# Transposes and values one unit behind the scores, and eight first weight chunks with buffers of their own

**Profiler page.** The page is one execution under the profiler, slowest core; times in us unless marked ns, Lnnn a source line. Parts: engine busy times, 40 slices in busy tenths (PEclk is TensorE's granted clock), DMA queues, the critical chain, the costliest instruction groups (busy, mean ns, idle before and its releaser), DMA issues.

```text
span 342.6 us, 6268 instructions
## 1 busy us (share of the span) xinstructions
PE 330.4 (96%) x2524; PEld 298.6 (87%) x2524; DVE 176.9 (52%) x257; ACT 158.9 (46%) x426; POOL 118.2 (35%) x130
## 2 busy tenths in 40 slices
PE   5789799999999999999999999999999999999997
PEld 4457687888888999999999999999999988888886
DVE  2465244444548747998453442699999981000000
ACT  3596467755744665200012223888898752010101
POOL 1674345433504888775337974000000000000000
PEclk9699899999999999999999999999999999999999
DMA  7986546651213000020002222101210001101111
GB/s 220 275 302 206 184 125 199 203 156 49 53 43 107 3 2 0 33 61 32 2 0 63 62 61 63 31 33 31 61 34 0 0 2 61 61 33 61 55 39 62
DMA packets 10893, 26.26 MB, mean 77 GB/s; under 512 B 1512, under 2 KB 1776, under 8 KB 10864
## 3 DMA queue, kind: packets, MB, share of 16 engines
q1 hardware_dynamic: 10856, 25.85, 24.5%
q10 hardware_dynamic: 8, 0.01, 0.0%
HBM read 22.70 MB, written 3.15 MB: 75 GB/s over the span
## 4 chain that ended last, share of the span: by engine, by line
PE 89%; POOL 5%; issue 3%; DMA 2%; SPq 0%; DVE 0%; ACT 0%; POOLq 0%
PE psum L419 82%; PE psum L521 3%; POOL a_sb L1007 2%; DMA qk_sb<-qk 2%; PE psum L490 2%; PE psum L507 2%; POOL wu_r L362 1%; POOL wv_r L362 1%; PE psum L477 1%; SPq L376 0%; ACT ob L976 0%; SPq L391 0%; SPq L375 0%; DVE wv_r L353 0%; DVE rinv L636 0%
## 5 line engine op out<-in xcount | busy, mean ns | idle before, releaser
L419 PE MATMUL psum<-y_r,i_hi 128*128 128x384 f32 x256 | 64.9, 334 | 0.0
L419 PE MATMUL psum<-sg_r,vn_r 128*128 128x384 f32 x288 | 50.1, 334 | 0.0
L419 PEld LDWEIGHTS psum<-sg_r,vn_r 128*128 128x128 f32 x288 | 49.9, 188 | 0.0
L419 PEld LDWEIGHTS psum<-y_r,i_hi 128*128 128x128 f32 x256 | 46.2, 188 | 0.0
L419 PE MATMUL psum<-y_r,i_lo 128*128 128x384 f32 x128 | 42.8, 334 | 0.0
L419 PE MATMUL psum<-x_r,wu_r 128*128 128x384 f32 x192 | 37.3, 346 | 2.5 <-POOL wu_r L362 2.0
L925 ACT ACTIVATE y_r<-yw 128x384 fp32r<-128x384 f32 x16 | 8.4, 526 | 61.6 <-DVE yw L735 61.6
L419 PEld LDWEIGHTS psum<-x_r,wu_r 128*128 128x128 f32 x192 | 33.2, 190 | 4.3 <-POOL wu_r L362 2.3
L419 PE MATMUL psum<-wv_r,x_r 128*128 128x512 f32 x144 | 36.7, 404 | 0.1
L1007 POOL TENSOR_TENSOR a_sb<-a_sb,rinv 128x384 f32<-128x384 f32 x24 | 19.9, 851 | 39.5 <-DVE rinv L636 39.5
L419 PE MATMUL psum<-gated_r,wo_r 128*128 128x384 f32 x192 | 33.4, 334 | 0.0
(11 more groups left out here) (89 smaller groups left out, 558.3 us busy)
## 6 DMA issues: line engine op xcount, KB each, us to landing
raw<-weights SPq DMA_DIRECT2D x37, 256.0 KB, 2.7
qk_sb<-qk SPq DMA_DIRECT2D x11, 640.0 KB, 5.5
v_sb<-v_win SPq DMA_DIRECT2D x12, 384.0 KB, 3.8
result<-ob SPq DMA_DIRECT2D x11, 256.0 KB, 2.0
qk_sb<-qk SPq DMA_DIRECT2D x2, 320.0 KB, 3.2
b_bc<-b_sg SPq DMA_DIRECT2D x1, 384.0 KB, 3.5
result<-ob SPq DMA_DIRECT2D x2, 128.0 KB, 1.7
mask_in<-masks ACTq DMA_DIRECT2D x1, 6.5 KB
```

Source lines behind the costliest of these rows:

```text
L419: last = nc.tensor.matmul(psum[0:m, bank, 0:n], stat(a, t), mov(b, t), start=(t == 0 and i == 0), stop=(t == tiles - 1 and i == 2))
```

**Timings so far.**

| what | us |
|---|---|
| median of 3 runs (lowest to highest) | 344.88 (344.76 to 346.81) |
| span of the profiled execution | 342.6 |
| TensorE busy | 330.4 (96%) |
| VectorE, ScalarE, GpSimd busy | 176.9, 158.9, 118.2 |
| scores of one unit in the middle (53.18 us on), with the mask's matmuls ahead | 0.89 + 0.34 |
| transposes of one unit, values of one unit | 0.65, 1.15 |
| v tile, u tile | 3.02, 2.35 |
| from the end of a unit's scores to its row sums on ScalarE (54.07 to 59.76) | 5.7 |
| reciprocal on VectorE, normalising on GpSimd | 0.19, 1.61 |
| copy of the transposed rows, one of the two parts of x | 1.2, 0.69 |
| high part of a chunk on VectorE, on ScalarE; low part on GpSimd | 0.4, 0.6; 1.3 |
| statistics of a tile to the next instruction (118.50 to 119.33); GELU of a v tile | 0.83; 0.6 |
| filler matmuls, at 11.21 us: 8 | 2.96 |

**Task.**

```python
# attention: 2 batches, 8 heads, 768 positions, head size 64
for c in range(nc):                       # chunks of 32 queries, context 16 left, 8 right
    k_full = concatenate([mem_k, k[l_start:r_end]])
    scores = scale * matmul(q_c, k_full.T)
    a = exp(scores - max(scores)); a = a / (sum(a) + 1e-09)
    out[c] = matmul(a, v_full)
# first layer: x is [2, 768, 512]
h = gelu(x @ w_in)
u, v = h[..., :512], h[..., 512:]
v_n = (v - mu) / sqrt(var + 1e-06) * g_ln
v_s = einsum('ts,bsd->btd', w_sg, v_n) + b_sg
x = x + (u * v_s) @ w_out
# second layer
h = relu(x @ w_in)
h = h * sigmoid(conv3(h, conv_w))
out = h @ w_out
```

**Modification.** The transposes and values of a unit move one step forward, and with them the tiles, the parts of x and the evictions. The first eight weight chunks get raw buffers of their own, in memory that the gate's matrix takes later; from chunk 8 on the three old ones are used. The list of loads and the places of the splits follow. Three filler matmuls are added in step 0 and the others move by a step. The orders of VectorE and ScalarE at the end of the attention are changed as shown.

```diff
--- before.py
+++ after.py
@@ -74,22 +74,22 @@
 F_AT = {what: f for f, what in enumerate(F_ORDER)}
 F_LATE = F_AT["u", 2, 1]
 F_LAST = F_AT["v", 11]
-ATTN_STEPS = NU + 2
+ATTN_STEPS = NU + 1
 
 
 def f_slots(i):
 
-    v = F_AT.get(("v", i - 3)) if 3 <= i < ATTN_STEPS else None
-    u = v - 1 if i >= 5 and v is not None else None
+    v = F_AT.get(("v", i - 2)) if 2 <= i < ATTN_STEPS else None
+    u = v - 1 if i >= 4 and v is not None else None
     return u, v
 
 
 def ring_order():
 
     ring = [("o", 0)]
-    for i in range(3, ATTN_STEPS):
+    for i in range(2, ATTN_STEPS):
         ring += [("f", f) for f in f_slots(i) if f is not None]
-        ring += [("o", i - 2)]
+        ring += [("o", i - 1)]
     return ring + [("f", f) for f in range(F_LATE, F_LAST)]
 
 
@@ -102,8 +102,9 @@
     return 6 + RING_AT["f", f] % 2 if f < F_LAST else (f - F_LAST) % 4
 
 
-SPLIT_AT = {4: 3, 5: 4, 6: 4, 7: 5, 8: 6, 9: 6, 10: 7, 11: 7, 12: 8, 13: 8, 14: 9, 15: 10, 16: 11}
-RAW_SLOT = [j % 3 if j < C_O else j % 2 for j in range(N_CHUNK)]
+SPLIT_AT = {8: 5, 9: 6, 10: 6, 11: 7, 12: 7, 13: 8, 14: 9, 15: 10, 16: 11}
+N_RAW = 3 + C_SG
+RAW_SLOT = [3 + j if j < C_SG else j % 3 if j < C_O else j % 2 for j in range(N_CHUNK)]
 RAW_PREV = [max([k for k in range(j) if RAW_SLOT[k] == RAW_SLOT[j]], default=None) for j in range(N_CHUNK)]
 RAW_TIMES = [RAW_SLOT[:j + 1].count(RAW_SLOT[j]) for j in range(N_CHUNK)]
 
@@ -112,13 +113,13 @@
 
 
     first = [("qk", 0), ("qk", 1), ("chunk", 0), ("chunk", 1), ("v", 0), ("chunk", 2), ("qk", 2), ("chunk", 3),
-             ("v", 1), ("qk", 3), ("chunk", 4), ("chunk", 5)]
+             ("v", 1), ("qk", 3), ("chunk", 4), ("chunk", 5), ("v", 2), ("chunk", 6), ("chunk", 7)]
     events = []
     for p in range(NU):
         events.append((p - QK_RING + 0.3, ("qk", p)))
-        events.append((3.2 if p == 2 else p + 0.9, ("v", p)))
-    for j in range(6, C_O):
-        events.append((SPLIT_AT.get(j - 3, 2) + 0.8, ("chunk", j)))
+        events.append((p - V_RING + 1.9, ("v", p)))
+    for j in range(C_SG, C_O):
+        events.append((SPLIT_AT[j - 3] + 0.8 if j - 3 in SPLIT_AT else 4.1, ("chunk", j)))
     return first + [e[1] for e in sorted(events) if e[1] not in first]
 
 
@@ -193,7 +194,9 @@
                 at("i2_lo", R_3, [P, KT, FF2], F32R)]
         o2_r = [at("o2_hi", R_1, [P, FT, DM], F32R),
                 at("o2_lo", R_3 + 16 * KB, [P, FT, DM], F32R)]
-        raws = [at(f"raw{i}", (R_RAW, R_RAW + 2 * KB, R_BS + 4 * KB)[i], [P, CH], F32) for i in range(3)]
+        R_FIRST = R_3 + 16 * KB
+        raws = [at(f"raw{i}", (R_RAW, R_RAW + 2 * KB, R_BS + 4 * KB)[i] if i < 3 else R_FIRST + 2 * KB * (i - 3),
+                   [P, CH], F32) for i in range(N_RAW)]
         ob = at("ob", R_RAW, [P, 2, DM], F32)
 
 
@@ -280,7 +283,7 @@
         qk_in = [sem(f"qk_in{i}") for i in range(QK_RING)]
         qk_first = sem("qk_first")
         v_in = [sem(f"v_in{i}") for i in range(V_RING)]
-        raw_in = [sem(f"raw_in{i}") for i in range(3)]
+        raw_in = [sem(f"raw_in{i}") for i in range(N_RAW)]
         w_hi = sem("w_hi")
         w_lo = sem("w_lo")
         scored = sem("scored")
@@ -533,20 +536,18 @@
                 u, v = f_slots(i)
                 if i < NU:
                     scores(i)
-                if i == 1:
-                    keep_busy(8)
-                if i == 3:
-                    attend(0)
+                if i <= 1:
+                    keep_busy((3, 8)[i])
                 if u is not None:
                     f_tile(u)
-                if i >= 2:
-                    transposes(i - 2)
-                if i == 2 or i == 3:
+                if i >= 1:
+                    transposes(i - 1)
+                if i == 1 or i == 2:
                     keep_busy(4)
                 if v is not None:
                     f_tile(v)
-                if i >= 3:
-                    attend(i - 2)
+                if i >= 1:
+                    attend(i - 1)
             for f in range(F_LATE, len(F_ORDER)):
                 f_tile(f)
 
@@ -672,29 +673,23 @@
                                         ALU.subtract, ALU.mult).then_inc(vn_ok, 1)
 
             for i in range(NU):
-                if i >= 4:
-                    x_parts(i - 3)
+                if i == 2:
+                    split_hi(dve, 3)
+                if i >= 2:
+                    x_parts(i - 2)
                 take_max(i)
-                if i >= 1:
-                    invert_sum(i - 1)
                 if i <= 1:
                     split_hi(dve, i)
+                if i >= 1:
+                    copy_transposed(i - 1)
                 if i == 1:
                     split_hi(dve, 2)
-                if i == 3:
-                    x_parts(0)
-                if i >= 2:
-                    copy_transposed(i - 2)
-                if i == 2:
-                    split_hi(dve, 3)
-            invert_sum(NU - 1)
-            x_parts(9)
-            copy_transposed(10)
-            statistics(0)
+                invert_sum(i)
             x_parts(10)
             copy_transposed(11)
+            statistics(0)
+            statistics(1)
             normalise(0)
-            statistics(1)
             x_parts(11)
             for i in range(2, B * ST):
                 statistics(i)
@@ -850,35 +845,34 @@
             for i in range(NU):
                 u = f_slots(i)[0]
                 before = f_slots(i - 1)[1]
-                for j in SPLIT_AT:
-                    if SPLIT_AT[j] == i and j < C_SG:
-                        split_hi(act, j)
                 if before is not None:
                     evict(before)
-                if i >= 4:
-                    copy_x(i - 3)
+                if i >= 2:
+                    copy_x(i - 2)
+                if i == 3:
+                    split_hi(act, 6)
                 for j in SPLIT_AT:
-                    if SPLIT_AT[j] == i and j >= C_SG:
+                    if SPLIT_AT[j] == i:
                         split_hi(act, j)
                 set_bias(i)
                 exps(i, 0)
-                if i == 3:
-                    copy_x(0)
                 if u is not None:
                     evict(u)
                 exps(i, 1)
                 guard_sum(i)
-
-
-            evict(F_AT["v", 8])
+                if i == 2:
+                    split_hi(act, 4)
+                    split_hi(act, 5)
+                if i == 3:
+                    split_hi(act, 7)
+
+
+            evict(F_AT["v", 9])
             gelu_v(0)
-            copy_x(9)
-            evict(F_AT["u", 1, 3])
+            copy_x(10)
             gelu_v(1)
-            evict(F_AT["v", 9])
+            vn_hi_part(0)
             gelu_v(2)
-            copy_x(10)
-            vn_hi_part(0)
             evict(F_AT["u", 2, 0])
             gelu_v(3)
             evict(F_AT["v", 10])
@@ -1021,11 +1015,18 @@
                                         ALU.pow).then_inc(rstd_ok, 1)
 
             split_lo(pool, 0)
-            split_lo(pool, 1)
             for i in range(NU):
                 normalise_rows(i)
-                if i <= 1:
-                    split_lo(pool, i + 2)
+                if i == 0:
+                    split_lo(pool, 1)
+                    split_lo(pool, 2)
+                if i == 1:
+                    split_lo(pool, 3)
+                if i == 2:
+                    for j in range(C_U, C_U + 3):
+                        split_lo(pool, j)
+                if i == 3:
+                    split_lo(pool, 7)
                 for j in SPLIT_AT:
                     if SPLIT_AT[j] == i + 1:
                         split_lo(pool, j)
```

**Predicted.** TensorE was taken to bound the kernel, never idle from about 40 us on. A 3.1 us lead at the start less 2.1 us at the handover gave 343.9 us, taken as 343.6 for steadier clocks; range 341.0 to 345.4 us.

**Outcome.** New time over old: 0.9937, so faster.

The changed kernel took 342.0 us (median of 19 runs, 339.26 to 344.45), the kernel before 344.35 us in the same series (340.92 to 346.81). The ratio is 0.9937, with a 95% interval of 0.9918 to 0.9957, so the change saves about 2.2 us (344.35 x 0.0063). Timed again in a second series, it was 343.31 us at a ratio of 0.9968 (0.9938 to 0.9998): a small gain both times.

What follows compares the result with a forecast made beforehand.

Steps and rivals of the forecast that it cites:

- The sum: Whole kernel: -3.1 us at the start plus 2.1 us at the handover gives -1.0, so 343.9 us, taken as 343.6.
- the class (within 1%): Whole kernel: time within 1% of the kernel before, chance 0.74; faster by over 1% 0.22, slower 0.04.
- The handover term: Handover to GELU: u(2,0)'s bank is freed after 5.1 us, v10 covers 3.0, so TensorE waits about 2.1 us.
- The start term: Start, to the values of unit 3: 44.99 - 40.6 - 1.3 gives TensorE a lead of 3.1 us.
- just in time: Start, first u tile: its fourth weight chunk is split at 35.2 us, so the 2.01 us stop goes.
- The first transposes: Start of the kernel: TensorE's first transposes run at about 14.2 us, where they ran at 16.35 before.
- steadier clocks: Start: may gain a little more, so 343.6 us was taken in place of 343.9.
- The middle: Attention loop: transposes come 10.6 us after a unit's scores, its softmax needs 7.5 us, so there is no wait.
- The strongest rival: Attention loop: softmax misses its transposes by 0.5 us or more in eight steps, costing 4 us, 348.5 us; slower by over 1%: 0.04.

**Why the prediction was right, and where its sizes were off.**

**The sum.** The prediction was 343.6 us, a gain near 1 us made of a lead of 3.1 us at the start and a loss of 2.1 us at the handover to the GELU stage, with 341.0 to 345.4 as its range. Measured were 342.0 us and a ratio of 0.9937 (0.9918 to 0.9957), 0.9968 in a repetition. The direction, the class (within 1%) and the two places where time is won and lost are right. The closeness of the sum is in part luck: in one trace of the changed kernel the start won 6.6 us and the handover lost 5.2, in a second trace the start won 3.7 and the handover lost 2.4, and each left a gain of 1.3 to 1.4 us, where about 1.0 was forecast. The forecast had both terms too small, and the two errors cancel.

**The main cause.** The change makes the kernel slightly faster because TensorE has more of its work ready in the first 40 us, where it had idle time, and it gives part of this back at the handover. With each unit's transposes and values one unit behind the scores, and the splits of the weights reordered to suit, TensorE gets its first tile of x @ w_in 1 to 4 us earlier (18.72 to 21.79 us instead of 22.86). From there to the last transposes it takes 76.6 us instead of 79.2, in every trace of a kernel with the whole change: the stop of 2.01 us for the last weight chunk of the first u tile is gone, and so is the lowered clock that followed it (0.81 to 0.85 from 35 to 45 us), which together outweigh the one more set of scores (1.24 us) in that stretch. So the last transposes come at 95.34 to 98.40 us in five traces, against 102.08 and 101.59 in the two traces with the old lag: 3.2 to 6.7 us of lead. The new raw buffers alone do not make it (the kernel before with them: 1.002). The shorter lag, the new orders of the splits and the three added filler matmuls were not tried apart, so which of them brings how much is not shown. Much of the lead is lost in one place, 2.4 us in both traces of the changed kernel, and 5.2 us in the one where the clock falls behind it (24.76 and 27.51 us from the last transposes to the gate's first product, 22.35 before). The values of unit 11 need the bank of tile u(2,0), and ScalarE evicts that tile only behind the high part of the normalised rows 0. With the two evictions that TensorE needs there put ahead of that high part, the wait was gone and the kernel took 338.92 us in four runs, a ratio of 0.9853 (0.9805 to 0.99) to the kernel before. So the order on ScalarE at the handover costs the change about 0.8 to 1.2% (0.9937 or 0.9968 less 0.9853, each difference known to about 0.5%), and what it brings as it stands is 0.3 to 0.6%. The traces give a like figure: the 2.4 us are 0.7%, the 5.2 us with the lowered clock 1.5%.

**The handover term** was 2.1 us: 5.1 us from the end of the last transposes to the eviction of u(2,0), less 3.0 us that the tile v10 covers. Measured were 5.2 us (96.17 to 101.35), 0.15 more to the start of the values, and a wait of 2.38 us, the same in both traces of the changed kernel and in the one with the old three raw buffers. The chain of waits of the changed kernel (start us, duration us) shows the way:

```profile
95.59 0.60 PE psum L510 x16
96.22 1.22 DVE at_sb L644
97.44 0.61 DVE bn L666
98.65 0.58 POOL rstd L1014
99.25 0.56 DVE vw L672
99.86 0.51 issue
100.36 0.61 ACT vw L828
100.98 0.39 ACT u_x L816
101.50 1.98 PE psum L524 x32
```

The copy of the transposed rows, one statistics pass, the reciprocal root on GpSimd, the normalisation, the high part, GELU 2 and the eviction stand in a row. The prediction counted both statistics passes; the second ran beside GpSimd's reciprocal root and was done 0.2 us before it. The forecast left that root out, about 1.0 us from the end of the first statistics to the normalisation, and counted 0.83 us of statistics in its place: one cost stood for another of nearly the same size, so that the term came out close by luck.

**What the term left out** is the clock. In one trace of the changed kernel the granted clock after the 2.38 us without work was 0.50, the lower level of 1.2 GHz, and the values and three tiles behind took 2.7 us longer (1.98 + 8.68 against 1.15 + 6.77). In a second trace of the same kernel the same wait left the clock at 1.00. Over all eight traces the clock fell in two of the four with a wait of 1.83 or 2.38 us there, and in none of the four without one or with filler in it. That fits idleness as the trigger with chance in it, but eight traces do not show it, and the changed kernel with 12 filler matmuls in that gap gained nothing clear of noise over the changed kernel (0.993, 0.9882 to 0.9977), so what the clock costs in the median stays open. The Trainium skill, page "TensorE: Matmul & The Clock Gate", section "Part 1: The HAM clock gate (the "warmup" mystery)", says that the clock has these two levels and that activity releases the lower one, with a transition point that varies from run to run for the same kernel; the granted clocks of 0.50 and 1.00 here agree with the two levels. What varies in these traces is another thing, whether the clock falls behind the same wait of 2.38 us.

**The start term** was 3.1 us and mis-sized: at the last transposes it measured 3.7 us in one trace of the changed kernel and 6.6 us in the other, and 5.5 us in the two kernels with an eviction moved, which start alike. The step that was right is the last weight chunk of u "just in time": its low part was done at 31.9 and 34.8 us (forecast 35.2), each time about 0.3 us before the tile needed it (an estimate from nine matmuls in 1.8 us before). Two steps failed. The first transposes were put at 14.2 us, the time at which the eight filler matmuls ahead of them ended before (11.21 + 2.96); they came at 11.69 and 13.37 us, since the fillers started sooner and took 1.58 us at the full clock, and what TensorE then waited for, 1.8 and 1.5 us, was GpSimd's normalised rows. And the forecast left out that the loading and the clock of the start vary from one execution to the next. First transfers that are issued in the same order and within 0.2 us of before let the first chunk's split begin anywhere from 8.22 to 10.61 us; GpSimd makes that chunk's low part ahead of the normalised rows, so a late chunk delays the first transposes. In the trace with 3.7 us the granted clock was 0.50 from 15 to 20 us, which cost it 1.6 us up to the first v tile against the traces with 5.5 us. The 0.3 us that the forecast added for steadier clocks can't be told apart from this. With three more filler matmuls in step 0, the granted clock of the first 10 us was 0.99 or 1.00 in six traces, against 0.87 and 0.88 in the two with the old lag, which lack them; that these fillers are the reason was not tried by themselves.

**The middle** was forecast without waits, and there are none: a full step takes 8.0 us after the change as before it (scores at 45.63 and 53.62 us in the chain of waits), and a unit's transposes come 10.3 us behind its scores (46.45 to 56.72), where 10.6 was forecast. The strongest rival, the softmax coming too late for its transposes, did not occur from the first u tile on; in the first steps the transposes did wait 0.3 to 1.8 us for the normalised rows. The time that the forecast gave for this rival does not follow from its own numbers: 4 us more are 347.6 us on the forecast of 343.6, or 348.9 on the kernel before, and not 348.5.

**The buffers.** The prediction gave them no term of their own. Alone, on the kernel before, they moved the time by nothing measurable (1.002, 0.9982 to 1.0058). With the rest of the change but the three old buffers, TensorE had to wait 2.25 us for unit 4's q and k, because the queue issues in order and a weight chunk ahead of them waited for its raw buffer. The request for q and k went out at 26.92 us, with the buffers at 18.63. In that trace the last transposes came at 100.26 us, 1.9 us later than in the latest trace with the buffers. In the time of that kernel (0.9957, 0.9917 to 0.9997) the difference is not resolved.

**What to carry to other kernels.**

This pipeline, made one stage shorter, moved its whole end forward. So follow the engine that was off the critical path through the handover to the next stage: here a bank that is freed behind an instruction with a long chain of its own became the new wait. Put evictions that the bounding engine needs ahead of work that only a later stage needs, and do it for each bank in turn, since freeing one only moved the wait to the next (2.38 us became 1.83, and went away with the second). A single trace of a kernel with an uneven start can mislead by several microseconds; compare the distance between two events inside each trace. Here the last transposes and the gate's first product lay 22.3 us apart without the wait and 24.8 with it, wherever the clock stayed up, and this repeated to 0.1 us, while the last transposes themselves moved by 3 us.

**What the runs showed of the hardware.**

First transfers issued in the same order, and within 0.2 us of one another, let the first weight chunk's split begin from 8.22 us in one execution to 10.48 in another of the same kernel. The granted clock of TensorE differed between these two executions as well, 0.91 and 0.50 from 15 to 20 us. In SyncE's queue a weight request that waited for its buffer held back the request for q and k behind it until 26.92 us; without that wait it went out at 18.63. An idle stretch of TensorE as short as 1.83 us was followed by a granted clock of 0.56 for the next 3.9 us, while one of 2.38 us twice left it at 1.00.
